# Reordering the first and last pairs of the second MLP, with the variance apart from the normalization and two earlier loads

**Profile.** How to read it: one execution, slowest core, us unless ns; L and a number is a source line. 1 busy time by engine, 2 the same in 40 slices (tenths; PEclk the granted TensorE clock), 3 DMA queues, 4 the chain that set the end, 5 groups by cost and what they waited for, 6 DMA issues and landing times.

```text
span 1214.6 us, 16162 instructions
## 1 busy us (share of the span) xinstructions
PE 1189.5 (98%) x6013; PEld 982.9 (81%) x6013; DVE 893.9 (74%) x1165; ACT 538.5 (44%) x744; POOL 305.7 (25%) x233
## 2 busy tenths in 40 slices
PE   8999999999999999999999999999889999999998
PEld 7878887887888888888888888897667888888887
DVE  7768768686774467878768787685688777777873
ACT  4544435335344344444344443443455555555542
POOL 5732414133141000000000000045433535353400
PEclk8999999999999999999999999999999999999999
DMA  9998877978865744362361623596455545353543
GB/s 230 252 264 259 247 253 223 273 228 260 275 201 169 260 166 169 105 221 94 120 209 43 217 104 104 180 287 191 131 147 177 179 129 183 126 186 123 167 136 121
DMA packets 211918, 225.07 MB, mean 185 GB/s; under 512 B 63208, under 2 KB 148224, under 8 KB 211712
## 3 DMA queue, kind: packets, MB, share of 16 engines
q1 hardware_dynamic: 206064, 212.50, 56.1%
q0 software_dynamic: 5728, 11.53, 3.2%
q10 hardware_dynamic: 48, 0.01, 0.0%
HBM read 128.51 MB, written 95.48 MB: 184 GB/s over the span
## 4 chain that ended last, share of the span: by engine, by line
PE 85%; DVE 5%; POOL 3%; DMA 2%; issue 2%; SPq 1%; ACT 1%; ACTq 0%; POOLq 0%; DVEq 0%
PE ps_y L1943 9%; PE ps_y L1944 9%; PE ps_y L1945 9%; PE ps_y L2029 5%; PE ps_y L2033 5%; PE ps_y L2031 5%; PE ps_y L2087 5%; PE ps_y L2088 5%; PE ps_y L2089 5%; PE ps_m L2029 3%; PE ps_m L2033 3%; PE ps_m L2031 3%; PE ps_m L2072 2%; PE ps_m L2068 2%; PE ps_m L2070 2%
## 5 line engine op out<-in xcount | busy, mean ns | idle before, releaser
L1943 PE MATMUL ps_y<-X,W 128*128 128x512 f32 x576 | 226.8, 394 | 0.0
L1945 PE MATMUL ps_y<-X,W 128*128 128x512 f32 x576 | 224.4, 390 | 0.0
L1944 PE MATMUL ps_y<-X,W 128*128 128x512 f32 x576 | 224.3, 389 | 0.0
L1420 DVE SCALAR_TENSOR_TENSOR gst<-gst,nslope,ps_y 128x512 f32<-128x512 f32 x144 | 104.4, 732 | 110.5 <-ACT gst L992 110.0
L992 ACT ACTIVATE gst<-ps_y 128x512 f32<-128x512 f32 x144 | 85.7, 596 | 222.0 <-PE ps_y L1945 161.8
L853 POOL TENSOR_TENSOR x2r<-x2r 128x256 f32<-128x256 f32 x18 | 24.3, 1352 | 420.9 <-DMA x2r<-x_scratch 420.9
L1943 PEld LDWEIGHTS ps_y<-X,W 128*128 128x128 f32 x576 | 108.1, 188 | 23.4
L1945 PEld LDWEIGHTS ps_y<-X,W 128*128 128x128 f32 x576 | 108.1, 188 | 22.8
L1944 PEld LDWEIGHTS ps_y<-X,W 128*128 128x128 f32 x576 | 108.2, 188 | 21.8
L2029 PE MATMUL ps_y<-rh,WOc 128*128 128x512 f32 (+1 forms) x320 | 117.9, 369 | 1.1 <-DVE rl L1582 1.1
L2087 PE MATMUL ps_y<-WO,zh 128*128 128x512 f32 x288 | 112.5, 391 | 5.8 <-DVE zl L1723 5.8
(11 more groups left out here) (189 smaller groups left out, 2537.4 us busy)
## 6 DMA issues: line engine op xcount, KB each, us to landing
g_scratch<-gst SPq DMA_DIRECT2D x144, 256.0 KB, 3.5
RX<-g_scratch SPq DMA_DIRECT2D x36, 512.0 KB, 3.6
z_scratch<-zb SPq DMA_DIRECT2D x36, 512.0 KB, 3.0
zt<-z_scratch SPq DMA_DIRECT2D x144, 128.0 KB, 2.9
ws_scratch<-whl SPq DMA_DIRECT2D x22, 512.0 KB, 4.2
RY<-g_scratch SPq DMA_DIRECT2D x18, 512.0 KB, 4.2
RZ<-g_scratch SPq DMA_DIRECT2D x18, 512.0 KB, 4.8
x2r<-x_scratch SPq DMA_DIRECT2D x18, 512.0 KB, 5.2
```

The lines of the kernel that those rows point to most:

```text
L1420: nc.vector.scalar_tensor_tensor(gst[:, n % 3, :], gst[:, n % 3, :], nslope[:, f:f + 1], ps_y[:, f % 4, :], ALU.mult, ALU.add).then_inc(g_ ...
L1943: nc.tensor.matmul(o, W1[:, f, 0, a, :], x[:, 0, a, :], start=(a == 0), stop=False)
L1944: nc.tensor.matmul(o, W1[:, f, 0, a, :], x[:, 1, a, :], start=False, stop=False)
L1945: mm = nc.tensor.matmul(o, W1[:, f, 1, a, :], x[:, 0, a, :], start=False, stop=(a == KT - 1))
```

**Timings so far.**

| what | value |
|---|---|
| time, median of 3 runs | 1219.75 us |
| the profiled execution's own time | 1216.43 us |
| its span | 1214.6 us |
| TensorE (PE) busy | 1189.5 us, 98% |
| VectorE (DVE) busy | 893.9 us, 74% |
| ScalarE (ACT) busy | 538.5 us, 44% |
| GpSimd (POOL) busy | 305.7 us, 25% |
| chain that ended last | PE 85%; DVE 5%; POOL 3%; DMA 2%; issue 2% |

**Computes.**

```python
def _moe2_ref(x, w_in, w_out, g_ln):        # x 4608x512, w_in 512x1024, w_out 1024x512
    h = x @ w_in
    h_max = np.max(h, axis=-1, keepdims=True)
    e = np.exp(h - h_max)
    sm = e / (np.sum(e, axis=-1, keepdims=True) + 1e-09)
    solu = h * sm
    mu = np.mean(solu, axis=-1, keepdims=True)
    var = np.mean((solu - mu) ** 2, axis=-1, keepdims=True)
    ln = (solu - mu) / np.sqrt(var + 1e-06) * g_ln
    return (ln @ w_out).astype(np.float32)
```

**Modification.** norm_tile is split: the operation that scales the sum of squares to the variance becomes norm_var, and norm_tile keeps the normalization and the transpose. The lists of all engines but TensorE are written in another order; load_x2(2) is issued in the last unit of the first MLP, load_x2(3) ahead of that unit's last two stores of x, and load_wo2(1) on GpSimd comes behind x2_sums(2).

```diff
-            def norm_tile(n, t):
+            def norm_var(n, t):
                 i = 2 * n + t
                 dve.wait_ge(sq_ok, i + 1)
                 nc.vector.tensor_scalar(st[:, t, 7:8], st[:, t, 6:7], 1.0 / F2, EPS_LN, ALU.mult,
                                         ALU.add).then_inc(var_ok, 1)
+
+            def norm_tile(n, t):
+                i = 2 * n + t
                 dve.wait_ge(rstd_ok, i + 1)
...
 # queue of SyncE
                 store_x2(u, 3, p1, c22_ok, 2 * (u + 1), y22_st)
+                if u == PAIRS:
+                    load_x2(2)
...
+            load_x2(3)
             store_x2(PAIRS, 1, u1, c12_ok, 2 * (PAIRS + 1), y12_st)
             store_x2(PAIRS, 2, v1, c21_ok, 2 * (PAIRS + 1), y21_st)
-            load_x2(2)
-            load_x2(3)
...
             for n in range(5, 15):
-                store_z(n - 1, 1)
                 store_out(n - 3, 0)
                 store_z(n - 1, 0)
                 load_z(n - 1, 0)
+                store_z(n - 1, 1)
                 load_z(n - 1, 1)
...
+            store_out(16, 1)
             store_out(16, 0)
-            store_out(16, 1)
+            store_out(17, 1)
             store_out(17, 0)
-            store_out(17, 1)
...
 # GpSimd
             load_wo2(0)
-            load_wo2(1)
             x2_low(1)
             x2_sums(2)
+            load_wo2(1)
             x2_sums(3)
...
 # ScalarE
             exp_tile(0, 0)
+            x2_high(2)
             first_copy(1)
+            square_tile(0, 0)
+            h11_copy(1)
             exp_tile(0, 1)
-            x2_high(2)
-            h11_copy(1)
-            square_tile(0, 0)
-            square_tile(0, 1)
             first_copy(2)
             x2_high(3)
+            square_tile(0, 1)
+            zt_high(0, 0)
+            h11_copy(2)
             exp_tile(1, 0)
-            zt_high(0, 0)
...
 # VectorE
             form_21(0)
-            tile_max(0, 1)
             tile_solu(0, 0)
             form_u(1)
-            tile_solu(0, 1)
             form_v(1)
             form_22(1)
+            tile_max(0, 1)
             form_12(1)
+            norm_var(0, 0)
+            norm_tile(0, 0)
             form_21(1)
-            norm_tile(0, 0)
+            tile_solu(0, 1)
+            form_u(2)
             tile_max(1, 0)
-            form_u(2)
             form_v(2)
+            norm_var(0, 1)
+            form_22(2)
             tile_max(1, 1)
-            form_22(2)
             norm_tile(0, 1)
             zt_low(0, 0)
...
             for n in range(5, 15):
+                norm_var(n - 1, 0)
+                norm_var(n - 1, 1)
                 norm_tile(n - 1, 0)
                 norm_tile(n - 1, 1)
...
                 tile_solu(n, 0)
+                tile_solu(n, 1)
                 zt_low(n - 2, 1)
-                tile_solu(n, 1)
```

More of the change, by code:

```diff
@@ L714, in _ @@
             load_x2(5)
-            store_out(0, 0)
             store_z(1, 0)
             load_z(1, 0)
+            store_z(1, 1)
+            store_out(0, 0)
             load_x2(6)
-            store_z(1, 1)
             load_z(1, 1)
-            store_out(0, 1)
             store_z(2, 0)
@@ L724, in _ @@
             load_z(2, 0)
+            store_z(3, 0)
             load_z(2, 1)
+            store_out(0, 1)
             store_z(3, 1)
-            store_z(3, 0)
             load_z(3, 0)
+            store_out(1, 1)
             store_out(1, 0)
+            load_x2(7)
             load_z(3, 1)
-            store_out(1, 1)
-            load_x2(7)
             for n in range(5, 15):
-                store_z(n - 1, 1)
                 store_out(n - 3, 0)
@@ L740, in _ @@
                 store_out(n - 3, 1)
+            store_z(14, 0)
+            store_out(12, 1)
+            store_out(12, 0)
             store_z(14, 1)
-            store_z(14, 0)
-            store_out(12, 0)
+            load_z(14, 1)
             load_z(14, 0)
-            load_z(14, 1)
+            store_out(13, 0)
+            store_out(13, 1)
             store_z(15, 1)
-            store_out(12, 1)
-            store_out(13, 0)
             store_z(15, 0)
-            store_out(13, 1)
             load_z(15, 0)
@@ L754, in _ @@
             store_z(16, 1)
+            load_z(16, 0)
             store_out(14, 0)
-            load_z(16, 0)
             load_z(16, 1)
@@ L761, in _ @@
             load_z(17, 0)
+            store_z(17, 1)
             store_out(15, 1)
-            store_z(17, 1)
             load_z(17, 1)
+            store_out(16, 1)
             store_out(16, 0)
-            store_out(16, 1)
+            store_out(17, 1)
             store_out(17, 0)
-            store_out(17, 1)
             for t in range(2):
@@ L906, in _ @@
             power(1, 1)
+            x2_sums(5)
             power(2, 0)
-            x2_sums(5)
+            power(2, 1)
             x2_sums(6)
-            power(2, 1)
+            power(3, 0)
             x2_low(5)
-            power(3, 0)
             power(3, 1)
@@ L920, in _ @@
             power(14, 1)
-            x2_sums(17)
             x2_low(16)
             power(15, 0)
+            x2_sums(17)
             power(15, 1)
@@ L1194, in _ @@
             exp_tile(0, 0)
+            x2_high(2)
             first_copy(1)
+            square_tile(0, 0)
+            h11_copy(1)
             exp_tile(0, 1)
-            x2_high(2)
-            h11_copy(1)
-            square_tile(0, 0)
-            square_tile(0, 1)
             first_copy(2)
             x2_high(3)
+            square_tile(0, 1)
+            zt_high(0, 0)
+            h11_copy(2)
             exp_tile(1, 0)
-            zt_high(0, 0)
             exp_tile(1, 1)
             square_tile(1, 0)
-            h11_copy(2)
             square_tile(1, 1)
             zt_high(0, 1)
+            x2_high(4)
+            first_copy(3)
+            exp_tile(2, 0)
+            square_tile(2, 0)
             out_copy(0, 0)
-            first_copy(3)
-            x2_high(4)
-            exp_tile(2, 0)
             zt_high(1, 0)
             exp_tile(2, 1)
+            h11_copy(3)
             out_copy(0, 1)
-            square_tile(2, 0)
             square_tile(2, 1)
-            h11_copy(3)
+            zt_high(1, 1)
             exp_tile(3, 0)
-            zt_high(1, 1)
-            out_copy(1, 0)
             first_copy(4)
             exp_tile(3, 1)
+            square_tile(3, 0)
+            zt_high(2, 0)
+            out_copy(1, 0)
             x2_high(5)
-            square_tile(3, 0)
             h11_copy(4)
-            zt_high(2, 0)
             square_tile(3, 1)
+            exp_tile(4, 0)
             zt_high(2, 1)
             out_copy(1, 1)
-            exp_tile(4, 0)
             exp_tile(4, 1)
@@ L1235, in _ @@
             for n in range(5, 15):
-                first_copy(n)
                 square_tile(n - 1, 1)
                 zt_high(n - 2, 0)
+                out_copy(n - 3, 0)
                 x2_high(n + 1)
-                out_copy(n - 3, 0)
+                first_copy(n)
                 zt_high(n - 2, 1)
@@ L1243, in _ @@
                 exp_tile(n, 0)
+                out_copy(n - 3, 1)
                 exp_tile(n, 1)
-                out_copy(n - 3, 1)
                 square_tile(n, 0)
+            out_copy(12, 0)
+            first_copy(15)
+            zt_high(13, 0)
             square_tile(14, 1)
-            first_copy(15)
-            out_copy(12, 0)
-            zt_high(13, 0)
             zt_high(13, 1)
+            out_copy(12, 1)
+            x2_high(16)
             h11_copy(15)
-            x2_high(16)
-            out_copy(12, 1)
             exp_tile(15, 0)
@@ L1257, in _ @@
             square_tile(15, 0)
+            first_copy(16)
+            square_tile(15, 1)
             out_copy(13, 0)
-            square_tile(15, 1)
             zt_high(14, 0)
+            out_copy(13, 1)
             x2_high(17)
-            first_copy(16)
             h11_copy(16)
@@ L1265, in _ @@
             exp_tile(16, 0)
+            zt_high(15, 0)
+            square_tile(16, 0)
+            first_copy(17)
             exp_tile(16, 1)
-            out_copy(13, 1)
-            square_tile(16, 0)
+            square_tile(16, 1)
+            h11_copy(17)
             out_copy(14, 0)
-            first_copy(17)
-            square_tile(16, 1)
-            zt_high(15, 0)
+            out_copy(14, 1)
             zt_high(15, 1)
-            h11_copy(17)
-            out_copy(14, 1)
             exp_tile(17, 0)
@@ L1278, in _ @@
             zt_high(16, 0)
+            square_tile(17, 0)
+            square_tile(17, 1)
             out_copy(15, 0)
-            square_tile(17, 0)
             zt_high(16, 1)
-            square_tile(17, 1)
             out_copy(15, 1)
@@ L1750, in _ @@
             form_12(2)
+            norm_var(1, 0)
             form_21(2)
+            norm_var(1, 1)
             tile_max(2, 0)
@@ L1754, in _ @@
             norm_tile(1, 0)
+            tile_max(2, 1)
             form_u(3)
-            tile_max(2, 1)
```

(64 more changed lines are left out.)

**Effect.** New time over old: 0.9907, so faster.

The changed kernel takes 1209.09 us (median of 4 runs, 1208.86 to 1210.45); the kernel before took 1220.34 us beside it (1219.53 to 1222.83). The ratio is 0.9907, 95% interval 0.989 to 0.9924: 11 us faster, where 6 were forecast. Times of one kernel scatter by a few microseconds from one execution to the next, so a single profiled execution can lie that far from its median. The direction was right, the size was not.

A forecast was written before the change was run, and what follows sets the result against it. TensorE was taken to bound the last stage once running, leaving gains at its start: 1.5 + 2.4 + 1.5 + 2 = 7.4 us, against 0.9 for a store; 6.5 us less, somewhat cut, gave 1213.7 us, between 1209.0 and 1218.5.

The forecast's parts named there:

- the later waits: TensorE's 1.15 us wait in 852 to 862 and about 5.8 us of waits to 914: 2 us counted as gain.
- a loop held to be of no account: From 914 to 1205 us TensorE is busy 291.00 of 291.00 us, so reordering VectorE, ScalarE or the queue gains nothing.
- the strongest way to a slower kernel: First pairs: VectorE's norm_tile(0, 0), before form_21(1), waits for GpSimd's power behind x2_low(2); with the tail, 1222 us; slower 0.09.
- The 1.75 us wait for form_22 of pair 1: Before 852 us, form_22(1) stands behind both tile_solu of pair 0; moving tile_solu(0, 1) behind it gains about 1.5 us.
- The wait for x of pair 2 and the clock behind it: Before 852 us: load issued some 14 us sooner removes the 2.42 us wait (2.4 counted) and 1.5 of 1.8 us of clock.
- The last stores: At the span's end: pair 17's first-tile store is issued behind the last copy, costing an estimated 0.9 us.
- the cut that was made for new waits: On the whole sum: the 6.5 us gain was somewhat cut for new waits, giving 1213.7 us; no separate size stated.

**Why the change gives 11 us where 6 were forecast.**

The main cause: TensorE's waits in the first pairs of the second MLP fall from 11.25 us (12.53 in a second profile of the kernel before) to 2.18 (3.03 in a second profile of the changed one), and with them goes a low clock worth 1.6 to 2.5 us: without the waits, the stretch from the first product to the last copy was 371.56 and 372.25 us before and 369.76 and 369.95 after. Together that stretch is 9.8 to 12.8 us shorter, and the end, from the start of the last copy on, 1.2 to 1.3 us longer; 8.6 to 11.5 us remain. Measured were 11.25, and 11.7 in a second comparison.

The forecast came to 6 us. The step that failed is its price for the later waits, 2 us of some 7, of which 4.75 went; the rest of the gap is one profiled execution read as if it were every one, and a loop held to be of no account.

**The later waits.** The forecast found 1.15 us for a block of h of pair 2 and 5.8 us behind it up to 914 us, and counted 2 us of the sum as gain, since z, sooner by 4 us, would only keep step with a TensorE that came sooner too. For z of pair 0 that held: its transpose ended at 26.8 us of the stretch before and at 22.4 after, and TensorE's wait for it was 0.91 us before and 1.33 after. But the three waits behind it, 0.36, 1.65 and 2.86 us, came down to 0.34 in all. They do not hang on the loads: with only the loads moved 3.95 us of them stayed, and with the new orders but the loads as before 0.71 us of waits were left there. The largest can be followed in the trace of the kernel before:

```profile
901.60 4.07 POOL L881 TENSOR_TENSOR x2lb<-x2r,x2hb 128x1792 fp32r<-128x1792 f32 x1 [5.14 <-ACT x2hb L1129]
905.62 0.56 POOL L886 TENSOR_TENSOR st<-st,mhalf 128x1 f32<-128x1 f32 x1
...
906.21 0.81 DVE L1714 TENSOR_SCALAR e<-e,st 128x1024 f32<-128x1024 f32 x1 [2.52 <-POOL st L886]
...
911.19 1.22 DVE L1723 TENSOR_TENSOR zl<-zt,zh 128x1024 fp32r<-128x1024 f32 x1
```

VectorE stood 2.52 us for the power of tile (3, 0), that is tile 0 of pair 3, which GpSimd did behind x2_low of pair 5, and zt_low of tile (2, 0), for which TensorE waited 2.86 us, came further down VectorE's list. The new order has that power ahead of x2_low and zt_low ahead of the normalization, and the same zt_low starts 13.6 us sooner, counted from the first product:

```profile
899.67 1.23 DVE L1727 TENSOR_TENSOR zl<-zt,zh 128x1024 fp32r<-128x1024 f32 x1 [1.18 <-ACT zh L1185]
```

What each engine's new list gives of this alone was not measured. That VectorE's list can bring such waits by itself was: two more moves in it, in pairs 0 to 2, made new ones of 0.53 and 1.66 us. Each wait should have been traced to its order, as the first two were.

**VectorE standing for a power behind x2_low.** The forecast named this as the strongest way to a slower kernel, for the power of pair 0 behind x2_low of pair 2. It did not come: x2_low ended at 847.8 us and the variance was asked for at 849.3. It was the kernel before that had it. There VectorE stood 2.14 us for that very power, and 2.52 us for the one behind x2_low of pair 5 (a third, of 1.15 us, stood behind x2_sums); in the changed kernel it stands at most 0.68 us for any.

**The loop.** The forecast said that TensorE, busy without a gap from 914 us on, leaves nothing to gain there. Right for the kernel before: with only the loop and the end changed it took 1220.47 us, ratio 1.0011. But with the new first pairs and the old loop the kernel took 1214.10 us, 5.1 less than the kernel before, and 7.4 more than the same kernel with the new loop. The new start makes a collision that the old loop's order lets through, and the split of the variance keeps it away. That 1214.10 lies beside the 1213.7 forecast is chance: its terms are others.

**The collision.** The power on GpSimd (the reciprocal root of the variance) releases the normalization on VectorE. Where GpSimd's queue has x2_low right behind the power and x2_low waits for nothing else, both start at the same moment, and the one that starts second is held up. In the kernel before, x2_low had still to wait for ScalarE, and started 0.43 us behind the normalization:

```profile
943.92 0.81 DVE L1714 TENSOR_SCALAR e<-e,st 128x1024 f32<-128x1024 f32 x1 [0.66 <-POOL st L886]
...
944.35 4.30 POOL L881 TENSOR_TENSOR x2lb<-x2r,x2hb 128x1792 fp32r<-128x1792 f32 x1 [0.47 <-ACT x2hb L1129]
```

The normalization took its 0.81 us and x2_low 4.30 in place of 4.05. With the variance joined to the normalization again in the changed kernel, x2_low was 0.07 us ahead, the normalization took 4.53 us in nine periods, and the kernel 1229.07 us. In the changed kernel both powers of a pair are asked for together, and both normalizations have begun before ScalarE lets x2_low start, the second one 0.51 us ahead of it:

```profile
952.15 1.43 POOL L887 TENSOR_TENSOR st<-st,mhalf 128x1 f32<-128x1 f32 x2 [8.51 <-DVE st L1712]
952.74 0.81 DVE L1718 TENSOR_SCALAR e<-e,st 128x1024 f32<-128x1024 f32 x1 [0.39 <-POOL st L887]
...
954.75 0.77 DVE L1718 TENSOR_SCALAR e<-e,st 128x1024 f32<-128x1024 f32 x1
955.26 4.19 POOL L882 TENSOR_TENSOR x2lb<-x2r,x2hb 128x1792 fp32r<-128x1792 f32 x1 [1.67 <-ACT x2hb L1130]
```

That GpSimd's operation is what holds VectorE up rests on two experiments that cut only x2_low into four pieces: the normalization fell from 4.53 to 1.77 us in both. The joined kernel went from 11.0 us over the kernel before to 3.4 under it, the one with the old loop from 5.1 under it to 9.6. The Trainium skill's page "SBUF — State Buffer", section "Who interferes with whom", describes an exclusive pair of ports that VectorE, in some of its modes, and GpSimd take in turn for a whole instruction, with the order of issue deciding who blocks. The 0.81, 1.77 and 4.53 us agree with it, but for one thing: the normalization ended 0.55 us behind x2_low, less than its own 0.81. In which mode it ran no trace here shows.

**The 1.75 us wait for form_22 of pair 1**, counted at 1.5: no wait is listed there after, and the idle time from 838 to 852 us is 0.15 in all, so the mechanism and the size were right. The loads are not what does it: with them alone earlier 1.29 us stayed. The first pairs' new orders, tile_solu of the second tile behind the forms of pair 1 among them, do.

**The wait for x of pair 2 and the clock behind it**, counted at 2.4 + 1.5: right in kind. With the loads alone earlier the kernel gained 4.1 us (ratio 0.9955), and with the loads put back it lost 7 to 9. Undersized by the execution that was read: there the wait was 2.42 us, in two other profiles with the old first pairs 3.91 and 3.89, and the second profile of the kernel before had a stretch 2.0 us longer. The profiled execution's own time was 1216.43 against a median of 1219.75; the terms were read from it and taken off the median as if every execution had them.

**The last stores**, counted at 0.9 us against the change, a figure with no row behind it: 1.31 in the first pair of profiles, 1.14 to 1.33 in all. Right in kind. A store is two transfers there, and four take 2.38 us to issue, so the second store adds 1.2.

**The sum.** From 6.05 us forecast, add 2.75 for the later waits; 0.7 for the 1.75 us wait, one of 0.15 us that was not counted, and the clock (0.25 + 0.15 + 0.3); 0.45 for the cut that was made for new waits; and take off 0.4 at the end: 9.55 us, which is the difference between the two first profiles. With 2.0 for the execution that was read it is 11.55, beside 11.25 measured. That last term is the difference of just two profiles, and two of the changed kernel differ by 1.04 us themselves, so the close agreement is partly luck.

What stays open: the first product of the second MLP comes up to 6.5 us sooner or later (827.15 to 833.62) from one profile to the next. Where, the traces show: TensorE's waits up to 800 us sum to 8.3 us in the earliest and 14.1 in the latest, and 6.5 to 11.0 of them lie in the first 100 us, far ahead of anything that was changed; why they vary, no run looked into. And no run moved x2_sums of pair 3, which GpSimd did for 4.1 us (843.86 to 847.99) ahead of x2_low of pair 2 in the kernel before, while TensorE was about to wait for that x2_low.

**What to carry to other kernels.**

Where an engine's queue holds a tiny operation that releases VectorE and right behind it a long one on GpSimd, look at the start times of both: half a microsecond (VectorE 0.43 us ahead, or 0.07 behind) decided between 0.81 and 4.53 us, in nine periods of a loop. Issue the tiny ones for all tiles together and early enough, or cut the long one in pieces. And look for a tiny one behind a long one: there VectorE stands for the long one, 2.14 and 2.52 us here. Trace every wait of the bound engine to the order that makes it, ahead of pricing any as "it only moves on", and compare the profiled execution's own time with the median before taking its waits off the median. A part of the kernel in which the bound engine never waits can still be the place where a faster start is lost.

**What was not expected of the hardware.**

A VectorE operation of 0.81 us took 4.53 us when a GpSimd operation of 4.05 us had begun 0.07 us ahead of it, and ended 0.55 us behind it.

And the cost of a stand of TensorE was not its length alone, nor the same each time. Behind 3.91 us the granted clock was 0.50 for four microseconds, 0.66 over ten. Behind 1.75 and 2.42 us, 3 us of matmuls apart, it was 0.83 over ten. Behind a stand of 2.86 to 2.88 us for z of the same tile it stayed at 1.00 in two profiles (both of the kernel before) and fell in two others: to 0.66 over 918 to 922 us with only the loop and the end changed, and to 0.71 over 909 to 914 with only the loads earlier. Behind a stand of 2.05 us it was 0.50 over 864 to 866 us, in the kernel with the variance joined and x2_low in pieces. The windows of 918 to 922 and of 864 to 866:

```profile
918.00:922.00 4.00, 4.00 (x13) 0.66 0.55 223
864.00:866.00 2.00, 2.00 (x6) 0.50 1.00 294
```
